# Six down products of a step in a row, ahead of the last up product

### Which function is being tuned?

```python
for e in range(E):                       # E = 8, x is 1536 x 512
    h = np.maximum(x @ w1[e], 0.0)       # w1[e] is 512 x 1024: "up"
    ye = h @ w2[e]                       # w2[e] is 1024 x 512: "down"
    out += P[:, e:e + 1] * ye            # P: gate, balanced in eight rounds
```

### What was edited?

In the steps of experts 1 to 6 (48 of the 80) the list has the up products 1, 5, 2, 6, 3, 7, then the six down products of the step before, then up product 4. Products 3 and 7 change places, and so do hidden blocks 1 and 3; the counts that the semaphores are compared with follow. The first down product of a step now asks for blocks 1 and 3 of its hidden columns by the later of the two. All other steps keep their order. No instruction of the computation is added or removed.

```diff
-    PRODUCTS = (1, 5, 2, 6, 7, 3, 4)
-    BLOCKS = (0, 3, 1, 2)
+    ORDERS = {True: ((1, 5, 2, 6, 3, 7, 4), (0, 1, 3, 2)), False: ((1, 5, 2, 6, 7, 3, 4), (0, 3, 1, 2))}
...
+    def in_row(n):
+        return 0 < steps[n][0] < NE - 1
...
+            def row():
+                for j in (1, 5, 2, 6):
+                    plan.append(("P", n, j))
+                    fill()
+                plan.append(("parts", n, 0))
+                plan.append(("P", n, 3))
+                fill()
+                plan.append(("P", n, 7))
+                plan.append(("parts", n, 1))
+                tile(0)
+                tile(1)
+                fill()
+                plan.append(("parts", n, 3))
+                tile(2)
+                tile(3)
+                fill()
+                tile(4)
+                tile(5)
+                plan.append(("P", n, 4))
+                plan.append(("parts", n, 2))
...
+            elif in_row(n):
+                row()
             else:
                 regular()
...
     def p_n(n, j):
-        return 7 * n + PRODUCTS.index(j) + 1
+        return 7 * n + ORDERS[in_row(n)][0].index(j) + 1
...
     def part_n(n, k):
-        return 4 * n + BLOCKS.index(k) + 1
+        return 4 * n + ORDERS[in_row(n)][1].index(k) + 1
+
+    def sum_n(n, k):
+        return 3 * n + ORDERS[in_row(n)][1].index(k) + 1
...
-                e.wait_ge(dve_lo, part_n(s, 1 if half else 2))
+                e.wait_ge(dve_lo, max(part_n(s, 1), part_n(s, 3)) if half else part_n(s, 2))
```

More of the change, by code:

```diff
@@ L734, in product @@
                 elif j == 5:
-                    e.wait_ge(*((dve_part, 3 * (n - 1) + 3) if n else first_use[Z_BANK]))
+                    e.wait_ge(*((dve_part, sum_n(n - 1, 1)) if n else first_use[Z_BANK]))
                 elif j == 2:
-                    e.wait_ge(*((dve_part, 3 * (n - 1) + 1) if n else first_use[W_BANK]))
+                    e.wait_ge(*((dve_part, sum_n(n - 1, 0)) if n else first_use[W_BANK]))
                 elif j == 6:
@@ L744, in product @@
                 elif j == 4:
-                    e.wait_ge(dve_part, 3 * n + 2)
+                    e.wait_ge(dve_part, sum_n(n, 3))
                 dst = bank[{5: Z_BANK, 3: Z_BANK, 2: W_BANK}.get(j, Y_BANKS[n % 2])]
@@ L944, in hidden @@
                     else:
-                        e.wait_ge(dve_part, 3 * n + BLOCKS.index(k) + 1)
+                        e.wait_ge(dve_part, sum_n(n, k))
                         raw.activation(hi, part[PART_OF[k]][:, :], ACT.Relu).then_inc(act_hi, 1)
@@ L952, in hidden @@
                     raw.activation(part[3][:, :], bank[Y_BANKS[n % 2]][:, 0:N], ACT.Relu).then_inc(act_sq, 1)
-                e.wait_ge(dve_sq, squared + BLOCKS.index(k) + 1)
+                e.wait_ge(dve_sq, part_n(n, k) - 4 * SQ0)
                 raw.activation(hi, part[PART_OF.get(k, 3)][:, :], ACT.Copy).then_inc(act_hi, 1)
```

### Where does the old version spend its time?

One profiled execution on the slowest core, in us unless ns is written; L12 is line 12 of the kernel. 1 busy time (PEld: TensorE's weight loads), 2 busy tenths in 40 slices (PEclk: granted clock), 3 DMA queues, 4 the chain that ended last, 5 costly groups with the idle time before them and its releaser, 6 DMA issues.

```text
span 1446.6 us, 19388 instructions
## 1 busy us (share of the span) xinstructions
PE 1404.8 (97%) x7279; PEld 1235.2 (85%) x7279; DVE 783.6 (54%) x1525; ACT 520.4 (36%) x1160; POOL 494.1 (34%) x489
## 2 busy tenths in 40 slices
PE   6989899999999999999999999999999999999998
PEld 4667689898898888889888889889888878988887
DVE  5656446555554554554554555555455566566665
ACT  4655453333333333333333333323333345432321
POOL 3441353283323323323323332422332253442310
PEclk9999999999999999999999999999999999999999
DMA  5332011001101101101100100101111010110102
GB/s 117 91 68 52 1 44 44 30 29 44 30 30 31 43 30 32 43 30 29 45 30 30 44 30 29 41 33 30 39 35 31 15 44 16 44 44 30 30 1 88
DMA packets 72595, 55.92 MB, mean 39 GB/s; under 512 B 40240, under 2 KB 60720, under 8 KB 72496
## 3 DMA queue, kind: packets, MB, share of 16 engines
q1 hardware_dynamic: 72496, 54.62, 13.1%
HBM read 51.46 MB, written 3.15 MB: 38 GB/s over the span
## 4 chain that ended last, share of the span: by engine, by line
PE 92%; DVE 3%; ACT 3%; issue 2%; POOL 1%; DVEq 0%; ACTq 0%; POOLq 0%
PE bank L772 45%; PE bank L751 39%; PE bank L681 3%; PE bank L654 1%; PE bank L629 1%; ACT prob L971 1%; PE bank L708 1%; PE bank L689 1%; PE bank L663 0%; ACT x_hi L890 0%; ACT pT L979 0%; POOL x_lo L1387 0%; DVE part L1117 0%; DVE prob L1209 0%; DVE x_sum L1093 0%
## 5 line engine op out<-in xcount | busy, mean ns | idle before, releaser
L1149 DVE SCALAR_TENSOR_TENSOR acc<-bank,gate,acc 128x512 f32<-128x512 f32 x336 | 252.1, 751 | 381.9 <-PE bank L772 381.9
L772 PE MATMUL bank<-dn_hi,hid_lo 128*128 128x512 f32 x960 | 381.2, 397 | 0.0
L772 PE MATMUL bank<-dn_lo,hid_hi 128*128 128x512 f32 x960 | 379.2, 395 | 0.0
L751 PE MATMUL bank<-x_hi,up_hi 128*128 128x384 f32 x1120 | 377.1, 337 | 2.2 <-DVE x_sum L1098 0.9
L751 PE MATMUL bank<-x_lo,up_hi 128*128 128x384 f32 x1120 | 377.1, 337 | 0.0
L772 PE MATMUL bank<-dn_hi,hid_hi 128*128 128x512 f32 x960 | 373.7, 389 | 2.1 <-DVE x_t L1081 1.0
L751 PE MATMUL bank<-x_hi,up_lo 128*128 128x384 f32 x1120 | 374.6, 334 | 0.0
L946 ACT ACTIVATE hid_hi<-part 128x384 fp32r<-128x384 f32 x192 | 100.8, 525 | 385.6 <-DVE part L1117 385.5
L751 PEld LDWEIGHTS bank<-x_hi,up_hi 128*128 128x128 f32 x1120 | 210.4, 188 | 26.0 <-ACT part L931 4.5
L751 PEld LDWEIGHTS bank<-x_lo,up_hi 128*128 128x128 f32 x1120 | 210.3, 188 | 20.9
L772 PEld LDWEIGHTS bank<-dn_hi,hid_lo 128*128 128x128 f32 x960 | 179.9, 187 | 38.2
(11 more groups left out here) (118 smaller groups left out, 1120.0 us busy)
## 6 DMA issues: line engine op xcount, KB each, us to landing
up_raw<-in_moe_w SPq DMA_DIRECT2D x32, 512.0 KB, 3.4
dn_raw<-in_moe_w SPq DMA_DIRECT2D x32, 512.0 KB, 3.5
up_raw<-in_moe_w_in SPq DMA_DIRECT2D x8, 512.0 KB, 3.6
dn_raw<-in_moe_w_out SPq DMA_DIRECT2D x8, 512.0 KB, 3.6
q_raw<-in_q SPq DMA_DIRECT2D x12, 256.0 KB, 3.9
k_raw<-in_k SPq DMA_DIRECT2D x12, 256.0 KB, 3.1
v_t<-in_v SPq DMA_DIRECT2D x12, 256.0 KB, 3.3
out<-acc SPq DMA_DIRECT2D x12, 256.0 KB, 2.0
```

The costliest lines, as they stand in the source:

```text
L751: i = raw.matmul(dst[:, 0:N], w[:, a, c, :], moving[:, m, c, :], start=(first and c == 0 and p == 0), stop=(c == 1 and p == 2), skip_group ...
L772: ins = raw.matmul(bank[D_BANKS[d % 2]][:, :], hid[:, 2 * j + half, cut], w[:, j, :], start=(j == 0 and p == 0), stop=(j == 1 and p == 2))
L1149: raw.scalar_tensor_tensor(acc[:, T, :], src, gate[:, T, x:x + 1], acc[:, T, :], ALU.mult, ALU.add).then_inc(dve_y, 1)
```

### How fast was the old version?

| what | value |
| --- | --- |
| median of 3 runs (lowest to highest) | 1452.06 us (1450.22 to 1454.51) |
| the profiled execution, its own time | 1448.4 us |
| its span | 1446.6 us |
| TensorE busy in the span | 1404.8 us (97%) |
| VectorE, ScalarE, GpSimd busy | 783.6, 520.4, 494.1 us |
| mean granted TensorE clock | 0.998 |
| chain of waits: share on TensorE | 92% |
| VectorE, sum of a product into `part` (L1117), mean | 555 ns |
| ScalarE, one `up_hi` piece of 128x512 (L912), one instance | 0.62 us |

### What was expected?

TensorE was taken as the bound, a step staying 7 x 1.04 + 6 x 1.39 = 15.62 us, with at most some 0.5 us of stalls added: 1452.5 us, range 1449 to 1458 us.

### Faster or slower?

Change in run time: +0.59%.

The changed kernel took 1460.08 us, median of five runs (1459.73 to 1465.18), beside 1453.87 us for the kernel before in five runs (1450.22 to 1454.51): a ratio of 1.0059, with an interval of 1.0038 to 1.008. It became slower, by 6 us in the medians.

What follows compares the result with a forecast made beforehand.

Steps and rivals of the forecast that it cites:

- the sum on VectorE's slack: Before a row's third down product: 2.99 us of VectorE and 1.64 us of ScalarE work fit 4.86 us, about 0.2 spare.
- some 0.5 us of stall in the whole kernel: At the third down product of a row: at most a small stall in half of the 48 steps, some 0.5 us in all.
- The strongest way to a slower time: VectorE's slack in the row overdrawn by about 0.25 us in 24 steps, through hand-overs and late weight pieces: 6 us, 1458 us.
- TensorE has nothing to give back: In the changed steps TensorE is always busy at full clock; fewer up/down changes save nothing, a step stays 15.62 us.

### Why was the prediction wrong?

It forecast no change, 1452.5 us within 1449 to 1458; measured were 1460.08 us, slower by 0.59% (0.38 to 0.8).

The main cause: in every other of the 48 steps VectorE's low part of hidden block 0 (`hid_lo`, made from two SBUF tiles) meets a weight piece of GpSimd (`up_lo`) and takes 1.40 us in place of 0.56. The addition that frees the bank of the row's first down product, D0, comes 0.85 us later, and the third, D2, which needs that bank, starts 0.55 us late. Two steps take 31.73 us with such a gap and 31.01 us without: 0.72 us, 17.2 us over 24 pairs. With GpSimd's last two pieces alone moved to the middle of the row, in all steps but the first, that low part took 0.56 us again, the gaps were gone from those steps, and the kernel took 0.9949 of the time before (0.9918 to 0.998).

Point by point:

- The step that failed was the sum on VectorE's slack. It set 2.99 us of VectorE work and 1.64 us of ScalarE work against 4.86 us of matmuls, found about 0.2 us to spare, and expected some 0.5 us of stall in the whole kernel. The chain was the right one, with nearly the right spare (without the collision the addition ends 2.41 us after D0's start, where 2.76 are allowed: 0.35 us), and the right half of the steps. But its low part was the mean of the rows of before, 0.56 us. The term that was mis-sized is this one: in its new place it measured 1.40 us, 0.84 more.
- That mean was taken where 115 of the stretch's 144 low parts had no piece of GpSimd beside them. The reorder pressed the up products, and with them ScalarE's and GpSimd's weight work, into the first half of the step, just where the low part now stands. The trace of before held a warning, ahead of the stretch (VectorE, then GpSimd):

```profile
188.22 1.32 DVE L1125 SCALAR_TENSOR_TENSOR hid_lo<-part,hid_hi 128x384 fp32r<-128x384 f32 x1 [0.59 <-ACT hid_hi L946]
...
187.83 1.29 POOL L1337 TENSOR_TENSOR up_lo<-up_sum,up_hi 128x512 fp32r<-128x512 f32 x1
```

- The low part reads `part` and `hid_hi`, both in SBUF. Instructions with one input in PSUM, the additions to `acc` and the sums, kept their 0.75 and 0.56 us beside GpSimd. So it seems to be the second SBUF input that makes the collision; no run changed the inputs themselves. The Trainium skill says so on the page "SBUF — State Buffer", section "Who interferes with whom": a VectorE instruction with two SBUF inputs contends with a GpSimd instruction that reads SBUF. By that rule the collision could have been foreseen, though not its 0.84 us, and the trace agrees in the main: 1.40 us beside GpSimd, 0.56 alone.
- The strongest way to a slower time that it named was this slack overdrawn, by 0.25 us in 24 steps, 6 us in all and 1458 us. The way was right and the size too small: 0.72 us, nearly three times that. Its reason, hand-overs and late weight pieces, was only a part of it. What overdrew the slack was GpSimd's piece; ScalarE's piece only made the low part start late enough for that to reach TensorE. With ScalarE's piece alone moved behind the high part of block 0, the low part began earlier, met less of GpSimd's work (0.69 us), no gap was left, and the kernel took 0.9945 of the time before (0.9918 to 0.9971). That 6 us were also measured between the medians is luck: it is a loss of 17.2 us, less a gain that the next point names, less some 4.6 us that are left to differences between launches.
- It held that TensorE has nothing to give back. That was wrong the other way: without the gaps two steps take 31.01 us in place of 31.28, 6.4 us over 24 pairs. From the third down product of a row on, one takes 1.36 us in place of 1.39. So 17.2 lost and 6.4 gained make the 10.8 us by which the 48 steps grew in the profile (12.15, less 1.39 that product 4 gives back behind them). Why a down product is faster in a row was not tried and stays open.

### What carries over to other kernels?

A mean duration holds for the place in which it was taken. Before work is pressed together on one engine, ask of each instruction that the new critical chain runs through what it shares with the others, here VectorE's instructions with two SBUF inputs beside GpSimd's, and give it the longest duration in the trace, not the mean, where the spare time is a few tenths of a microsecond. Here the mean of the low part was 0.56 us and the longest in the trace of before 1.32 us. An order that looks worse can be good with its background work moved: the same row of down products was 0.5% faster than the kernel before once GpSimd did its last two weight pieces later (in all steps but the first), or ScalarE did its own behind the high part of block 0.

### What did the runs show of the hardware that was not expected?

- A low part that met GpSimd ended 0.41 or 0.42 us after the end of a GpSimd piece, however long it had stood: all 72 of them that took over 0.62 us in the changed kernel's stretch did.
- At the end of which piece VectorE is let in is not always the same. With GpSimd's last two pieces made to start just ahead of the low part, it ended 0.4 us after the first of them. With the two pieces held back to the middle of the row in every step, one low part started at 315.09 us and ended at 318.49, though a GpSimd piece ended at 316.01 and three more began and ended in between. No run here tells why.
- That last low part left TensorE a gap of 2.49 us between two starts, and a fall of the granted clock followed. Busy time by stretch there (columns: length, then busy us and instructions of TensorE, its weight loads, VectorE, ScalarE, GpSimd; granted clock, DMA share, GB/s):

```profile
318.00:320.70 2.70, 1.49 (x6) 1.23 (x7) 1.81 (x3) 0.00 (x0) 2.62 (x4) 0.99 0.38 146
320.70:323.90 3.20, 3.20 (x9) 2.55 (x8) 1.09 (x2) 0.00 (x0) 3.20 (x3) 0.50 0.00 0
323.90:330.00 6.10, 6.10 (x36) 6.10 (x36) 1.52 (x3) 3.76 (x9) 6.10 (x5) 0.99 0.00 0
```

  For about 3 us TensorE worked at 0.50 of full speed, the lower of its two levels (1.2 GHz), with matmuls of 512 columns 0.43 us apart in place of 0.23. The short gaps of the changed kernel, 0.78 us between two starts, had no such fall behind them: its clock from 700 to 900 us is 1.00.
